# Routing counts by twelve products of two tiles, with ScalarE taking one half out

### Which function is being tuned?

```python
def reference(q, k, v, f_logit, w_in, w_out, w_gate, w1, w2):   # attention: B, H, S, D = 4, 8, 768, 48
    f = 1.0 / (1.0 + np.exp(-f_logit))
    for t in range(S):
        state = f[:, :, t, :, None] * state + np.einsum('bhd,bhe->bhde', k[:, :, t], v[:, :, t])
        y[:, :, t] = np.einsum('bhd,bhde->bhe', q[:, :, t], state)
    x = y.transpose(0, 2, 1, 3).reshape(3072, 384)
    h = x @ w_in                                    # 384 x 2048
    x = np.maximum(0.01 * h, h) @ w_out             # 2048 x 384
    flat = (x @ w_gate).flatten()                   # 3072 tokens x 8 experts
    assigned, counts, cap = -np.ones(3072), np.zeros(8), 384
    for idx in np.argsort(-flat):
        tok, e = idx // 8, idx % 8
        if assigned[tok] >= 0 or counts[e] >= cap:
            continue
        assigned[tok] = e
        counts[e] += 1
    for e in range(8):
        mask = assigned == e
        out[mask] = np.maximum(x[mask] @ w1[e], 0.0) @ w2[e]    # 384 x 1024 x 384
```

### What was edited?

The counts take two tiles of tokens in each product: the same weights, 16 moving columns, the even tile's sums in 8 columns and the odd tile's in the next 8. The weights are the window of the odd tile, so the even tile's sums for the 32 ways stand 32 partitions higher up, at `even_at`. ScalarE reads that half and writes CAP - 0.5 less it into `room` at `ways_at`; VectorE compares the other half with `room`. The flags are kept per expert (8 columns); TensorE sums them per expert, and VectorE takes the largest with a reduction before it narrows. In the order, the sum of the flags comes two places behind its count instead of one and the next count four behind it instead of five; the fills come five places behind the bases instead of four, which makes a choice 48 places long instead of 46. The 16 rests of expert 0's weights, which stood at every second tile, are put behind the flag comparisons where one is due, and at a tile's start only when more than one is due.

```diff
--- before.py
+++ after.py
@@ -186,9 +186,11 @@
         above_flat = carve((FOLD - 1 + TT) * WAYS, dt=BF16)
         above = above_flat[:, (FOLD - 1) * WAYS:].rearrange("p (g w) -> p g w", w=WAYS)
         ways_at = slice(P - WAYS, P)
+        even_at = slice(P - 2 * WAYS, P - WAYS)
         counted = carve(EXPERTS, TT, dt=BF16)
         row_sure, row_maybe, filled, is_full = (carve(EXPERTS, dt=BF16) for _ in range(4))
-        flag = carve(2, dt=BF16)
+        room = carve(EXPERTS)
+        full_ways = carve(1)
         restart_tile = carve(EXPERTS, TT, dt=BF16)
         carve = carver(y_pair[:].rearrange("p b n -> p (b n)"))
         row_hot = carve(TT, P, dt=BF16)
@@ -220,6 +222,7 @@
         out_slots = [out_tile[:, i, :] for i in range(WIN - 1)] + [gate_flat[:, 0:DM]]
         turn_slots = [turned[:, i, :] for i in range(2)] + \
             [xT[:, 1].rearrange("p k n -> p (k n)")[:, i * DM:(i + 1) * DM] for i in range(TURN_SLOTS - 2)]
+        count_area = ps_k[:, 40:40 + 2 * EXPERTS]
         join_area = ps_gate[:, 0:ST * EXPERTS]
 
         f_in = [sem(f"f_in{i}") for i in range(PAIRS)]
@@ -290,6 +293,7 @@
         routed = sem("routed")
         above_ready = sem("above_ready")
         counts_done = sem("counts_done")
+        room_ready = sem("room_ready")
         flag_ready = sem("flag_ready")
         ways_done = sem("ways_done")
         chosen_ready = sem("chosen_ready")
@@ -503,9 +507,9 @@
                 at += gap
                 yield at, step, 0, 0
             for p in range(EXPERTS - 1):
-                for gap, step in ((3, "choose"), (9, "count0"), (1, "ways0"), (5, "count1"), (1, "ways1"),
-                                  (5, "count2"), (1, "ways2"), (5, "count3"), (1, "ways3"), (5, "count4"),
-                                  (1, "ways4"), (5, "rank"), (4, "fill")):
+                for gap, step in ((3, "choose"), (9, "count0"), (2, "ways0"), (4, "count1"), (2, "ways1"),
+                                  (4, "count2"), (2, "ways2"), (4, "count3"), (2, "ways3"), (4, "count4"),
+                                  (2, "ways4"), (5, "rank"), (5, "fill")):
                     at += gap
                     yield at, step[:-1] if step[-1].isdigit() else step, p, int(step[-1]) if step[-1].isdigit() else 0
             for gap, step, n in ((3, "last", 0), (6, "base", 0), (3, "slot", 0), (3, "tile", 0), (3, "hot", 0), (3, "hot", 1),
@@ -517,20 +521,28 @@
 
 
             steps = list(route_order())
+            due = rests = 0
             for n in range(TILES):
                 if n + GB < TILES + 1 and n > 0:
                     yield "split_g", n + GB - 1
                 if n >= FIRST_PIECE and (n - FIRST_PIECE) % 8 == 0 and n < FIRST_PIECE + 32:
                     yield "round_piece", (n - FIRST_PIECE) // 8
                 if n >= FIRST_PIECE and (n - FIRST_PIECE) % 2 == 1 and n < FIRST_PIECE + 32:
-                    yield "piece_rest", (n - FIRST_PIECE) // 8, (n - FIRST_PIECE) % 8 // 2
+                    due += 1
+                if due > rests + 1:
+                    yield "piece_rest", *divmod(rests, 4)
+                    rests += 1
                 for s in range(ST):
                     yield "down", n, s
                     while steps and steps[0][0] <= n * ST + s:
-                        yield "route", *steps.pop(0)[1:]
+                        step = steps.pop(0)
+                        yield "route", *step[1:]
+                        if step[1] == "count" and due > rests:
+                            yield "piece_rest", *divmod(rests, 4)
+                            rests += 1
                 if n % FT == 0 and n > 0:
                     yield "x2", n // FT - 1
-            assert not steps, steps
+            assert not steps and rests == 16, (steps, rests)
             yield "x2", NB - 1
 
         def weight_piece(n, half):
@@ -802,7 +814,7 @@
                     .then_inc(route_consts, 1)
                 nc.gpsimd.memset(ones, 1.0).then_inc(route_consts, 1)
                 nc.gpsimd.memset(above_flat[:, 0:(FOLD - 1) * WAYS], 0.0).then_inc(route_consts, 1)
-                nc.gpsimd.memset(flag, 0.0).then_inc(route_consts, 1)
+                nc.gpsimd.memset(is_full, 0.0).then_inc(route_consts, 1)
                 nc.gpsimd.memset(restart_tile, 1.0).then_inc(route_consts, 1)
                 pool.wait_ge(route_consts, 10)
                 nc.gpsimd.memset(restart_tile[:, :, 0:1], 0.0).then_inc(route_consts, 1)
@@ -1056,10 +1068,18 @@
                     nc.scalar.activation(y_rows[:, s, :], acc_banks[s][:, 0:DM], ACT.Copy).then_inc(y_rows_ready, 1)
 
 
+            def room_left(p, n):
+
+                act.wait_ge(counts_done, p * ROUNDS + n + 1)
+                nc.scalar.activation(room[ways_at], count_area[even_at, 0:EXPERTS], ACT.Copy, scale=-1.0, bias=CAP - 0.5)\
+                    .then_inc(room_ready, 1)
+
             act.wait_ge(up_done, TOKENS // BLK * FT)
             for what, *a in down_order():
                 if what == "split_g":
                     round_g(*a)
+                elif what == "route" and a[0] == "count":
+                    room_left(*a[1:])
                 elif what == "round_piece":
                     round_expert(0, *a, 0)
                 elif what == "x2":
@@ -1277,15 +1297,16 @@
 
             def flag_full(p, n):
 
-                dve.wait_ge(counts_done, p * ROUNDS + n + 1)
-                ts(is_full[ways_at], ps_k[ways_at, 0:EXPERTS], CAP - 0.5, None, ALU.is_ge, ALU.max,
-                   accum_out=flag[ways_at, 0:1]).then_inc(flag_ready, 1)
+                dve.wait_ge(room_ready, p * ROUNDS + n + 1)
+                tt(is_full[ways_at], count_area[ways_at, EXPERTS:2 * EXPERTS], room[ways_at], ALU.is_ge)\
+                    .then_inc(flag_ready, 1)
 
             def narrow(p, n):
 
                 dve.wait_ge(ways_done, p * ROUNDS + n + 1)
                 to, width = (threshold[(n + 1) % 2], WAYS + 1) if n < ROUNDS - 1 else (bounds, 2)
-                link(stt(out=to, in0=ps_k[:, 8:9].to_broadcast([P, width]), scalar=steps[:, n:n + 1],
+                link(nc.vector.tensor_reduce(full_ways, ps_k[:, 0:EXPERTS], AX.X, ALU.max))
+                link(stt(out=to, in0=full_ways.to_broadcast([P, width]), scalar=steps[:, n:n + 1],
                          in1=base[:, 0:width], op0=ALU.mult, op1=ALU.add))
                 if n < ROUNDS - 1:
                     for g in PARTS:
@@ -1639,17 +1660,18 @@
                 rnd = p * ROUNDS + n
                 if n == 0:
                     pe.wait_ge(chosen_ready, p + 1)
-                for g in range(TT):
+                for g in range(0, TT, 2):
                     for m, part in enumerate(PARTS):
                         if g == part.start:
                             pe.wait_ge(above_ready, rnd * len(PARTS) + m + 1)
-                    last = nc.tensor.matmul(ps_k[:, 0:EXPERTS], above_flat[:, g * WAYS:g * WAYS + P], counted[:, :, g],
-                                            start=g == 0, stop=g == TT - 1)
+                    last = nc.tensor.matmul(count_area, above_flat[:, (g + 1) * WAYS:(g + 1) * WAYS + P],
+                                            counted[:, :, g:g + 2].rearrange("p e g -> p g e"),
+                                            start=g == 0, stop=g == TT - 2)
                 last.then_inc(counts_done, 1)
 
             def count_ways(p, n):
                 pe.wait_ge(flag_ready, p * ROUNDS + n + 1)
-                nc.tensor.matmul(ps_k[:, 8:9], ones, flag[:, 0:1], start=True, stop=True)\
+                nc.tensor.matmul(ps_k[:, 0:EXPERTS], ones, is_full, start=True, stop=True)\
                     .then_inc(ways_done, 1)
 
             def row_bases(p):
```

### What did one profiled run look like?

The page is one execution under the profiler, slowest core; times in us unless marked ns, Lnnn a source line. Parts: engine busy times, 40 slices in busy tenths (PEclk is TensorE's granted clock), DMA queues, the critical chain, the costliest instruction groups (busy, mean ns, idle before and its releaser), DMA issues.

```text
span 852.5 us, 16562 instructions
## 1 busy us (share of the span) xinstructions
PE 822.7 (96%) x6413; PEld 756.2 (89%) x6413; DVE 476.9 (56%) x1148; ACT 358.2 (42%) x742; POOL 227.4 (27%) x221
## 2 busy tenths in 40 slices
PE   6789999999999999999999999999999999999995
PEld 5677888898888889889999898999999999999995
DVE  8576666666766634547888887887712212212220
ACT  5554555555555434432333432333224544444431
POOL 5730111100111111210000000000036778677731
PEclk8889999999999999999999999999999999999998
DMA  8844545555454436643644643443143554545500
GB/s 237 215 146 142 144 146 157 155 168 148 145 144 131 130 116 227 195 161 109 208 128 115 192 121 94 140 140 95 46 158 115 169 185 146 190 140 175 175 28 28
DMA packets 59974, 123.68 MB, mean 145 GB/s; under 512 B 8336, under 2 KB 37392, under 8 KB 59904
## 3 DMA queue, kind: packets, MB, share of 16 engines
q1 hardware_dynamic: 49152, 80.40, 33.6%
q0 software_dynamic: 10368, 41.89, 13.8%
q10 hardware_dynamic: 384, 0.44, 0.2%
HBM read 83.37 MB, written 34.60 MB: 138 GB/s over the span
## 4 chain that ended last, share of the span: by engine, by line
PE 84%; DVE 3%; ACT 1%; DMA 1%; issue 1%; SPq 0%; POOL 0%; ACTq 0%; DVEq 0%
PE ps_h L1518 15%; PE ps_h L1520 13%; PE ps_h L1519 13%; PE ps_heads L1518 4%; PE ps_heads L1520 4%; PE ps_heads L1519 4%; PE ps_gate L1571 3%; PE ps_u L1518 3%; PE ps_heads L1467 3%; PE ps_gate L1518 3%; PE ps_u L1519 3%; PE ps_u L1520 2%; PE ps_gate L1520 2%; PE ps_gate L1519 2%; PE ps_k L1646 2%; PE ps_y L1493 2%
## 5 line engine op out<-in xcount | busy, mean ns | idle before, releaser
L1518 PE MATMUL ps_h<-x_hi,w_hi 128*128 128x384 f32 x576 | 203.7, 354 | 4.3 <-DVE x_lo L1146 3.8
L1520 PE MATMUL ps_h<-x_hi,w_lo 128*128 128x384 f32 x576 | 195.2, 339 | 0.0
L1519 PE MATMUL ps_h<-x_lo,w_hi 128*128 128x384 f32 x576 | 195.2, 339 | 0.0
L982 ACT ACTIVATE g_hi<-qk 128x384 fp32r<-128x384 f32 x128 | 67.1, 525 | 158.6 <-PE ps_h L1520 82.1
L1518 PEld LDWEIGHTS ps_h<-x_hi,w_hi 128*128 128x128 f32 x576 | 108.7, 189 | 28.0 <-issue 21.3
L1151 DVE TENSOR_TENSOR w_raw<-ps_h,w_raw 128x384 f32<-128x384 f32 x128 | 71.2, 557 | 107.2 <-ACT w_raw L952 106.3
L785 POOL DMA_DIRECT2D g_kept<-w_raw x64 | 34.7, 542 | 290.5 <-DVE w_raw L1151 290.4
L952 ACT ACTIVATE w_raw<-ps_h 128x384 f32<-128x384 f32 x128 | 62.6, 490 | 110.3 <-PE ps_h L1520 109.0
L1519 PEld LDWEIGHTS ps_h<-x_lo,w_hi 128*128 128x128 f32 x576 | 108.9, 189 | 0.0
L1520 PEld LDWEIGHTS ps_h<-x_hi,w_lo 128*128 128x128 f32 x576 | 108.7, 189 | 0.0
L831 POOL TENSOR_TENSOR w_lo<-w_raw,w_hi 128x1536 fp32r<-128x1536 f32 x28 | 98.1, 3515 | 38.8 <-ACT w_hi L1028 38.7
(11 more groups left out here) (228 smaller groups left out, 1606.1 us busy)
## 6 DMA issues: line engine op xcount, KB each, us to landing
g_kept<-w_raw POOLq DMA_DIRECT2D x64, 384.0 KB, 3.0
qk<-g_kept SPq DMA_DIRECT2D x64, 384.0 KB, 3.3
w_raw<-w SPq DMA_DIRECT2D x32, 768.0 KB, 4.5
qk<-qkf SPq DMA_DIRECT2D x64, 144.0 KB, 3.8
vals<-v SPq DMA_DIRECT2D x32, 144.0 KB, 2.9
qk<-qkf SPq DMA_DIRECT2D x60, 72.0 KB, 2.5
x_rows<-cum_rel POOLq DMA_DIRECT2D x21, 192.0 KB, 4.2
xT<-y_pair SPq DMA_DIRECT2D x46, 72.0 KB, 3.0
```

The costliest lines, as they stand in the source:

```text
L982: nc.scalar.activation(g_hi[:, n % GB, :], g_raw[:, slot, n % 2 * BLK:(n % 2 + 1) * BLK], ACT.Copy)\
L1518: nc.tensor.matmul(to, a_hi, b_hi, start=start, stop=False)
L1519: nc.tensor.matmul(to, a_hi, b_lo, start=False, stop=False)
L1520: last = nc.tensor.matmul(to, a_lo, b_hi, start=False, stop=stop)
```

### How long did it take before?

| | before |
|---|---|
| median of 3 runs | 852.96 us (851.31 to 854.39) |
| the profiled execution's own time | 854.27 us |
| its span | 852.5 us |
| TensorE busy | 822.7 us, 96% |
| VectorE busy | 476.9 us, 56% |
| ScalarE busy | 358.2 us, 42% |
| granted TensorE clock, mean | 0.985 |

### What happened to the run time?

Change in run time: -1.4%.

The kernel takes 840.99 us (840.01 to 842.32) where the kernel before takes 853.53 us beside it; the ratio is 0.9861, with a 95% interval of 0.9845 to 0.9876. That is 12.5 us less, inside the predicted range and beyond the 9.5 us that the prediction worked out. The profiled execution took 840.01 us, its span is 838.3 us.

What follows compares the result with a forecast made beforehand. TensorE was taken to bound the routing; 11.2 us off the counts, against 1 to 3 us of new waits and with part of the old 3.1 us wait removed, gave about 9.5 us less: 843.5 us, range 840.5 to 847.5.

Steps and rivals of the forecast that it cites:

- What bounds the stage: From 391 to 587 us TensorE sets the time, busy 78.5 of 80 us, so what is taken off it comes off the end.
- The longer chain: Count through ScalarE and VectorE to the flags: 1.2 to 1.3 us against about 1.45 us of room, fits by little.
- The old waits: TensorE's old 3.1 us wait in the routing: moving rests away from the choosing steps should remove part of it.
- the count term: Routing counts: twelve products of 16 columns take 0.32 us instead of 0.64 us, over 35 counts 11.2 us less.
- new waits: Rounds with a rest: VectorE work of 3.9 us against a TensorE round of some 3.7 us, adding 1 to 3 us.
- The strongest way to the other side: ScalarE hop misses its place every round as VectorE lags: 0.35 us or more, 35 rounds, 12 us, 854 us; slower 0.03.

### Why was the prediction right, and where its terms were off?

**What bounds the stage: right.** The forecast was that TensorE sets the time while the routing runs, so that what is taken off it comes off the end. With 12 products added per count, and nothing else, which hold TensorE for 0.37 us each time (35 x 0.37 = 13.0 us), the stage from the first routing product to the first clock-keeping one grew by 11.1 us and the kernel took 849.21 instead of 840.99 us.

**The main cause: half the products in a count.** Halving the 24 products of each of 35 counts took the usual round from 4.03 to 3.76 us, 35 x 0.27 = 9.5 us. With the new order alone and the old counts, the kernel took 847.56 us (0.9948 of before) and the stage 232.3 us; the changed kernel has 840.99 us (0.9861) and 224.5 us. So the counts are worth 7.8 us by the stage and 7.4 us by the ratios (give or take some 2 us) of the 12.5 us as the code stands, and the order the rest. The two parts are not a plain sum: with the new counts and the moved rests on the old places the kernel took 849.92 us (0.9962), 3.2 us less than before, so much of what the counts save is only kept with the new places.

**The size of that term: too large.** The prediction gave each of the twelve products of 16 columns the 27 ns of a product of 8, 0.32 us a count and 11.2 us in all, on the ground that width is free at this size. It drew this from the permutation, whose 24 columns lie side by side. The columns of a count do not, they stand 48 bytes apart (eight of one tile, then eight of the next), and such a product takes about 31 ns; 12 x 4 ns x 35 is the 1.7 us by which the term was too large. Twelve added products with strided columns held TensorE for 0.37 us (30.8 ns each), with 16 columns side by side for 0.31 us (25.8 ns each), near the 25 to 26 ns of the permutation's 24. So width was free where the columns lay together; strided columns cost 12 x 5 ns x 35 = 2.1 us here. The Trainium skill, TensorE: Matmul & The Clock Gate, section Back-to-back issue gap, gives about 25 ns as the floor of a product with 1 to 64 columns; the 25.8 ns side by side agree, the strided 30.8 ns lie above it. The Trainium skill, SBUF — State Buffer, section Door 1: The DMA port swizzle, says that SBUF has lines of 16 bytes and that each access that crosses to a new line pays a penalty; here each column lies on another line than the one before it, and the trace agrees in direction.

**The longer chain: right that it fits, wrong that it would cost 1 to 3 us.** The prediction put 1.2 to 1.3 us from the start of a count to the flags against 1.45 us of room. It is 0.94 us to the flags, and their sum comes 1.52 us after the start of its count. The prediction had VectorE short by 0.2 us in each round with a rest in it (3.9 us of work in some 3.7 us). In the changed kernel six of the eight rounds with a rest keep their usual 3.76 us, and VectorE is busy for 3.1 to 3.6 us of them; its three comparisons, for instance, took 1.10 us and not 1.26 us. So the work just fits, and TensorE came late in three rounds only, two of them with rests, by 1.7 us in all.

**The old waits: the step that failed.** The prediction let the moved rests remove part of 3.1 us of waits. In fact, what the rounds and choices have over their usual length fell from 5.7 us to 1.7 us, by 4.0 us, and mostly by the second place between a count and the sum of its flags. With the rests moved alone the kernel took 851.80 us (0.9987) and kept a wait of 1.5 us; with the new places added the waits for flags fell to 0.2 us and it took 847.56 us; with the rests put back in the changed kernel it took 842.80 us and its waits were 1.2 us. The room is where VectorE's lag behind the choosing steps and ScalarE's 1.47 us roundings go. The fills' fifth place came in the same edit, and no run took it apart: with all the old places put back, the bases and fills came 2.3 us late in all, beside the flags' sums. One more product came late before the change, behind the last count,
```profile
598.28 0.18 PE L1667 MATMUL ps_k<-log_f,vals 128*128 128x8 bf16 x1 [0.33 <-DVE log_f L1231]
```
0.67 us after the start of the product ahead of it; in the changed kernel that distance is 0.17 us.

**The clock: not in the sum.** The prediction counted no part of the granted clock. Before the change TensorE waited 1.5 us for the flags and then ran 3.2 us at 0.50 (1.2 GHz), with products 0.32 us apart instead of 0.175 us: some ten products, about 1.4 us, which are part of the 5.7 us. After the change the longest wait for the flags is 0.8 us, and no such stretch follows. With the old places put back, a wait of 1.7 us was followed by one again, and so was one of 1.5 us with only the rests moved. But before the change a second wait of 1.45 us, 33 us after the first, was not, so these traces give no length of wait from which the clock falls.

**The sum.** The stage lost 14.3 us: 9.5 us from the rounds, 4.0 us from late products between counts and 0.5 us from the one behind the last count; 0.3 us are left. From the first clock-keeping product to the first product of the experts, the changed kernel's trace gave 1.8 us back, and the rest of the kernel differs little, so that some 12.5 us are left, as measured. That the time came out well inside the range owes something to luck: against the 9.5 us worked out, the count term was 1.7 us too large and the 1.8 us behind the stage were not in it, while 1 to 3 us of new waits did not come and the old waits gave 4.5 us where the working had room for about a third of a microsecond. The strongest way to the other side, that the hop misses its place in every round, did not happen with two places of room. With one place instead of two the flags' sum came late in some rounds, and the kernel took 849.92 us.

### What carries over to other kernels?

Where many small products run on an engine that sets the time, fewer products pay even if each gets wider; lay the wider operand's columns side by side, or count their stride as a cost. When a step of such a loop is handed to another engine, judge its room by the longest thing that engine may have in hand at that moment, not by the clean round: one more place of distance cost nothing here and kept 8.9 us. And look at what stands behind a single long wait: one of 1.5 us here brought 1.4 us at the lower clock on top, and another of 1.45 us nothing.

### What did the runs show of the hardware that was not expected?

A small product's cost depends on the stride of its moving columns, not only on its weights: 30.8 ns for 16 bf16 columns in two runs of 8 that stand 48 bytes apart, 25.8 ns for 16 side by side, 27.1 ns for 8 that stand 48 bytes apart.

The handover to the experts took 1.8 us longer in the changed kernel's trace. From the first clock-keeping product to the first product of expert 0 it took 618.74 - 605.30 = 13.4 us, before 11.7 us. In the chain there stands the last store (start, length, what):
```profile
606.01 3.58 DMA x_rows<-cum_rel
```
The last store took 3.58 us from issue to landing, where 1.9 us is the median before. Its stretch (604 to 612 us) holds one transfer of 0.02 MB more, on a queue of the kind that brings instructions:
```profile
q8 instruction: 1, 0.02, 1.0%
```
All eight traces fit this. In three the transfer starts while the stores are under way: the changed kernel, the one with the rests put back (stores of 4.0 us, handover 13.8 us) and the one with the old places (4.2 us, 15.2 us). In the other five no such transfer starts in that stretch, the stores take 1.9 us and the handover 11.7 us. That the instruction transfer delays the stores is what the traces suggest; no run tested it.
